# Routing of a mixture of experts: counts and places by other matmuls, a first index table for two tiles, gates gathered by token

### What does this kernel compute?

```python
# r, k, v, w: (4, 8, 768, 48); x = attention as (3072, 384)
for t in range(S):
    cur = einsum('bhd,bhe->bhde', u[None] * k[:, :, t], v[:, :, t])
    y[:, :, t] = einsum('bhd,bhde->bhe', r[:, :, t], state + cur)
    state = w[:, :, t, :, None] * state + einsum('bhd,bhe->bhde', k[:, :, t], v[:, :, t])
do_compute = x @ w_skip > 0               # per token
xc = x[do_compute]
logits = xc @ w_gate                      # 8 experts
e_idx = argmax(logits)
p = exp(logits - max); p /= p.sum() + 1e-9
gate_w = p[e_idx]
y[e_idx == e] = gate_w * (relu(xc @ w1[e]) @ w2[e])   # 384 -> 1024 -> 384
x[do_compute] = xc + y
h = x @ w_in                              # 384 -> 2048
out = (h * clip(h + 3, 0, 6) / 6) @ w_out # 2048 -> 384
```

### What was edited?

- Logits are summed in two parts instead of four: the matmuls of pairs of heads accumulate in PSUM, with the weight columns laid out so that two pairs share their nine logit columns.
- VectorE scans the one-hot matrix along the units first; TensorE then sums the counts per expert (`COUNT`) and the rank of each token (`RANK`, two matmuls that accumulate). The counts are rounded up to tiles in integers.
- The tables hold token numbers alone. A first table of four columns (two tiles) is made by 24 matmuls ahead of the full one, and the gathers of the first two tiles take their indices from it directly. The full table follows.
- The gates are transposed on TensorE, copied by ScalarE and stored by token to `gate_by_token` in DRAM. In the expert loop GpSimd gathers a tile's 2 x 128 gate values by the indices in `to_col`, and the gated add waits for them.
- `before` is one more constant, and the last row of `gate_by_token` is set to zero at the start.

```diff
...
                 pool.sem_inc(x, LEAD)
-            for t in (last1, ident[:], linit, ew, bones, u_d, state[0], state[1], zrow[:]):
+            for t in (last1, ident[:], linit, ew, bones, u_d, state[0], state[1], before[:], zrow[:]):
                 nc.gpsimd.memset(t, 0.0).then_inc(consts, 1)
...
                                     base=0, pattern=[[1, P]], channel_multiplier=-1).then_inc(consts, 1)
+            nc.gpsimd.affine_select(out=before[:], in_=before[:], compare_op=ALU.is_gt, fill=-1.0,
+                                    base=0, pattern=[[1, P]], channel_multiplier=-1).then_inc(consts, 1)
...
             pool.dma_start(xa[N:N + 1, :], zrow[:]).then_inc(sc_out, 16)
+            pool.dma_start(gate_by_token[N:N + 1, :], zrow[:, 0:1]).then_inc(gate_zero, 16)
...
-            def gather():
+            def gather(at):
                 for i in range(SB):
                     pool.indirect_dma_start(out=xg[:, i, :], out_offset=None, in_=xa[:, :],
-                                            in_offset=bass.IndirectOffsetOnAxis(ap=from_col[i][:], axis=0)).then_inc(xg_in, 16)
-
-            pool.wait_ge(tables, 1)
+                                            in_offset=bass.IndirectOffsetOnAxis(ap=at[i], axis=0)).then_inc(xg_in, 16)
+
             for s in range(RAW):
...
             pool.wait_ge(sc_out, 16)
-            columns(from_col, 0)
-            pool.wait_ge(cols_done, SB)
-            gather()
+            pool.wait_ge(tables0, 1)
+            gather([idx_first[:, i:i + 1] for i in range(SB)])
             ready(pool, keep_done, 0)
             ready(pool, gx_done, 0)
-            columns(from_col, 1)
-            pool.wait_ge(cols_done, 2 * SB)
-            gather()
+            gather([idx_first[:, SB + i:SB + i + 1] for i in range(SB)])
+            pool.wait_ge(tables, 1)
+            pool.wait_ge(gate_out, 16)
+            pool.wait_ge(gate_zero, 16)
             with pool.Fori(0, tiles) as t:
...
                 columns(from_col, t + 2)
-                pool.wait_ge(cols_done, t * (2 * SB) + 3 * SB)
+                pool.wait_ge(cols_done, t * (2 * SB) + SB)
                 pool.sem_inc(turns, 1)
-                gather()
+                gather([x[:] for x in from_col])
                 pool.wait_ge(sc_out, t * (16 * SB) + 16)
                 pool.sem_inc(turns, 1)
+                pool.wait_ge(gate_in, t * (16 * SB))
+                pool.sem_inc(turns, 1)
                 columns(to_col, t)
-                pool.wait_ge(cols_done, t * (2 * SB) + 4 * SB)
+                pool.wait_ge(cols_done, t * (2 * SB) + 2 * SB)
                 pool.sem_inc(turns, 1)
+                for i in range(SB):
+                    pool.indirect_dma_start(out=gate_col[i][:], out_offset=None, in_=gate_by_token[:, :],
+                                            in_offset=bass.IndirectOffsetOnAxis(ap=to_col[i][:], axis=0)).then_inc(gate_in, 16)
                 ready(pool, yg_done, t * SB + (SB - 1))
...
+            flat = "p a b -> p (a b)"
+            link(nc.vector.memset(reset, 1.0))
+            link(nc.vector.memset(reset[:, :, 0:1], 0.0))
             ready(dve, log_done, UNITS - 1)
-            lg = logits[:, :, 0:E]
-            flat = "p a b -> p (a b)"
-            link(nc.vector.tensor_reduce(logits[:], lparts[:].rearrange("p n (a g) -> p n g a", a=PAIRS), X, ALU.add))
+            lg, skip = logits[:, :, 0:E], logits[:, :, E]
+            link(nc.vector.tensor_tensor(logits[:], lparts[:, :, 0, :], lparts[:, :, 1, :], ALU.add))
             link(nc.vector.tensor_reduce(top, lg, X, ALU.max))
...
-            link(nc.vector.tensor_scalar(oneh, dif, 0.0, None, ALU.is_equal))
-            link(nc.vector.tensor_tensor(pref, oneh, along(prio[:], UNITS, E), ALU.mult))
+            link(nc.vector.scalar_tensor_tensor(out=pref, in0=dif, scalar=0.0, in1=along(prio[:], UNITS, E),
+                                                op0=ALU.is_equal, op1=ALU.mult))
             link(nc.vector.tensor_reduce(slot, pref, X, ALU.max))
-            link(nc.vector.tensor_tensor(oneh, down(slot, UNITS, E), along(prio[:], UNITS, E), ALU.is_equal))
-            link(nc.vector.tensor_scalar(act01, logits[:, :, E], 0.0, None, ALU.is_gt))
-            link(nc.vector.tensor_tensor(oneh, oneh, down(act01, UNITS, E), ALU.mult), oneh_done)
-
+            link(nc.vector.scalar_tensor_tensor(out=pick, in0=skip, scalar=0.0, in1=slot, op0=ALU.is_gt, op1=ALU.mult))
+            link(nc.vector.tensor_tensor(oneh, down(prio[:], E, UNITS), along(pick, E, UNITS), ALU.is_equal))
+            link(nc.vector.tensor_tensor_scan(cumt.rearrange(flat), reset.rearrange(flat), oneh.rearrange(flat), 0.0,
+                                              ALU.mult, ALU.add), oneh_done)
+
+            link(nc.vector.tensor_scalar(far, skip, 0.0, FAR, ALU.is_le, ALU.mult))
             dve.wait_ge(ex_done, 1)
...
             link(nc.vector.tensor_scalar(gate, gate, 1e-9, None, ALU.add))
-            link(nc.vector.reciprocal(gate, gate))
-            link(nc.vector.tensor_copy(gate_hi[:], gate))
-            link(nc.vector.tensor_tensor(gate_lo, gate, gate_hi[:].bitcast(F32), ALU.subtract))
-
-            link(nc.vector.memset(reset, 1.0))
-            link(nc.vector.memset(reset[:, :, 0:1], 0.0))
-            dve.wait_ge(cnt_done, 1)
-            link(nc.vector.tensor_copy(tot, TOT.rearrange("p (i e) -> p e i", e=E)))
-            link(nc.vector.tensor_tensor_scan(cumt.rearrange(flat), reset.rearrange(flat), tot.rearrange(flat), 0.0,
-                                              ALU.mult, ALU.add))
-
-            link(nc.vector.tensor_tensor(cmp, cumt[:, :, UNITS - 1:UNITS].to_broadcast([P, E, UNITS]),
-                                         along(step_sl[:], E, UNITS), ALU.is_gt))
-            link(nc.vector.reduce_sum(ntile, cmp, X))
-            link(nc.vector.tensor_tensor_scan(tend, ones[:, 0:E], ntile, 0.0, ALU.mult, ALU.add))
-
-            link(nc.vector.tensor_tensor(ecmp, down(iota_p[:, 0:COLS], COLS, E - 1), along(tend[:, 0:E - 1], COLS, E - 1),
-                                         ALU.is_ge))
+
+            dve.wait_ge(count_done, 1)
+            link(nc.vector.tensor_scalar(up_i, COUNT, float(SL - 1), None, ALU.add))
+            link(nc.vector.tensor_scalar(room_i, up_i, 8, 8, ALU.arith_shift_right, ALU.logical_shift_left))
+            link(nc.vector.tensor_copy(room, room_i))
+            link(nc.vector.tensor_tensor_scan(tend, ones[:, 0:E], room, 0.0, ALU.mult, ALU.add))
+            link(nc.vector.tensor_tensor(tbase, tend, room, ALU.subtract))
+            link(nc.vector.tensor_tensor(ecmp, down(step_sl[:, 0:TILES + 2], TILES + 2, E - 1),
+                                         along(tend[:, 0:E - 1], TILES + 2, E - 1), ALU.is_ge))
             link(nc.vector.reduce_sum(esum, ecmp, X))
             link(nc.vector.tensor_copy(etab[:], esum[0:1, :]))
-            link(nc.vector.tensor_scalar(ntiles[:], tend[0:1, E - 1:E], 1.0, None, ALU.max), plan)
-            link(nc.vector.tensor_tensor(tbase, tend, ntile, ALU.subtract))
-
-            link(nc.vector.tensor_tensor(cumt, cumt, tot, ALU.subtract))
-            link(nc.vector.tensor_scalar(tbase, tbase, float(SL), None, ALU.mult))
-            link(nc.vector.tensor_tensor(cumt, cumt, down(tbase, E, UNITS), ALU.add))
-            link(nc.vector.tensor_tensor(pref, CNT.rearrange("p (i e) -> p i e", e=E),
-                                         cumt.rearrange("p e i -> p i e"), ALU.add))
-            link(nc.vector.tensor_tensor(pref, pref, oneh, ALU.mult))
-            link(nc.vector.reduce_sum(slot, pref, X))
-
-            link(nc.vector.tensor_scalar(act01, act01, -FAR, FAR, ALU.mult, ALU.add))
-            link(nc.vector.tensor_tensor(slot_i, slot, act01, ALU.add))
+            link(nc.vector.tensor_scalar(ntiles[:], tend[0:1, E - 1:E], 1.0 / SL, 1.0, ALU.mult, ALU.max), plan)
+            link(nc.vector.reciprocal(gate, gate), gate_done)
+
+            dve.wait_ge(rank_done, 1)
+            link(nc.vector.tensor_tensor(place, RANK.rearrange("p (e i) -> p e i", e=E), down(tbase, E, UNITS), ALU.add))
+            link(nc.vector.tensor_tensor(place, place, oneh, ALU.mult))
+            link(nc.vector.reduce_sum(slot, place.rearrange("p e i -> p i e"), X))
+            link(nc.vector.tensor_tensor(slot_i, slot, far, ALU.add))
             link(nc.vector.tensor_scalar(pos_i, slot_i, P - 1, None, ALU.bitwise_and))
             link(nc.vector.tensor_scalar(til_i, slot_i, 7, None, ALU.arith_shift_right))
-            link(nc.vector.tensor_copy(pos_f, pos_i))
-            link(nc.vector.tensor_copy(til_f, til_i))
-            link(nc.vector.tensor_tensor(til_oh, down(til_f, UNITS, COLS), along(iota_p[:, 0:COLS], UNITS, COLS),
+            link(nc.vector.tensor_tensor(first_oh, down(til_i, UNITS, FIRST), along(iota_p[:, 0:FIRST], UNITS, FIRST),
                                          ALU.is_equal))
```

(150 more changed lines are left out.)

### What did one profiled run look like?

How to read it: one execution, slowest core, us unless ns; L and a number is a source line. 1 busy time by engine, 2 the same in 40 slices (tenths; PEclk the granted TensorE clock), 3 DMA queues, 4 the chain that set the end, 5 groups by cost and what they waited for, 6 DMA issues and landing times.

```text
span 776.4 us, 13482 instructions
## 1 busy us (share of the span) xinstructions
PE 704.6 (91%) x4842; PEld 651.8 (84%) x4842; DVE 429.1 (55%) x625; ACT 298.8 (38%) x546; POOL 115.1 (15%) x144
## 2 busy tenths in 40 slices
PE   2999898962599999984999999999999999999997
PEld 1988787862599999983989899999989999999986
DVE  5899998977476776673654433333343333334332
ACT  0434344421255555552543333333333333334322
POOL 6233444300322223331000000000000000000000
PEclk9999999985699999997999999999999999999999
DMA  8787777114355665643440200110020011001001
GB/s 336 267 290 278 279 276 271 63 62 162 122 198 208 228 234 207 226 149 128 117 127 2 81 0 0 42 39 0 0 81 0 0 37 44 0 0 41 1 1 41
DMA packets 27816, 90.06 MB, mean 116 GB/s; under 512 B 3590, under 2 KB 15914, under 8 KB 22544
## 3 DMA queue, kind: packets, MB, share of 16 engines
q1 hardware_dynamic: 18000, 74.03, 27.0%
q10 hardware_dynamic: 7456, 9.46, 3.4%
q0 software_dynamic: 2336, 6.26, 2.3%
HBM read 73.25 MB, written 17.30 MB: 117 GB/s over the span
## 4 chain that ended last, share of the span: by engine, by line
PE 74%; DVE 5%; DMA 1%; issue 1%; POOL 0%; ACT 0%; POOLq 0%; DVEq 0%; SPq 0%
PE psum L991 23%; PE psum L990 23%; PE psum L989 23%; PE psum L1024 1%; PE psum L985 1%; PE psum L942 1%; DVE attention L549 1%; PE psum L973 1%; DVE attention L531 1%; DMA experts<-xa_dram,from_col 1%; DMA last<-xb_dram 1%; DVE attention L540 0%; PE psum L952 0%; DMA xb_dram<-experts,to_col 0%; DVE logits L606 0%
## 5 line engine op out<-in xcount | busy, mean ns | idle before, releaser
L731 DVE SCALAR_TENSOR_TENSOR last<-last,psum 128x512 f32<-128x512 f32 x96 | 65.9, 687 | 163.0 <-ACT last L857 163.0
L989 PE MATMUL psum<-wm_hi,g_hi 128*128 128x384 f32 x384 | 129.6, 338 | 0.0
L991 PE MATMUL psum<-wm_hi,g_lo 128*128 128x384 f32 x384 | 129.5, 337 | 0.0
L857 ACT ACTIVATE last<-psum,three 128x512 f32<-128x512 f32 x96 | 66.3, 690 | 163.2 <-PE psum L991 163.2
L990 PE MATMUL psum<-wm_lo,g_hi 128*128 128x384 f32 x384 | 128.9, 336 | 0.0
L989 PE MATMUL psum<-xT_hi,wm_hi 128*128 128x512 f32 x288 | 112.3, 390 | 1.6 <-DVE xT_lo L716 1.6
L991 PE MATMUL psum<-xT_hi,wm_lo 128*128 128x512 f32 x288 | 113.7, 395 | 0.0
L990 PE MATMUL psum<-xT_lo,wm_hi 128*128 128x512 f32 x288 | 113.5, 394 | 0.0
L735 DVE TENSOR_TENSOR g_lo<-last,g_hi 128x512 fp32r<-128x512 f32 x96 | 66.5, 693 | 67.3 <-PE psum L991 53.6
L860 ACT CAST g_hi<-last 128x512 fp32r<-128x512 f32 x96 | 59.7, 622 | 74.6 <-DVE last L731 74.6
L989 PEld LDWEIGHTS psum<-wm_hi,g_hi 128*128 128x128 f32 x384 | 72.2, 188 | 3.7
(11 more groups left out here) (135 smaller groups left out, 1131.7 us busy)
## 6 DMA issues: line engine op xcount, KB each, us to landing
experts<-w_in_dram SPq DMA_DIRECT2D x17, 1536.0 KB, 6.7
attention<-wrkv_dram SPq DMA_DIRECT2D x24, 1024.0 KB, 5.5
attention<-wrkv_dram SPq DMA_DIRECT2D x24, 260.0 KB, 2.9
last<-wm_in_dram SPq DMA_DIRECT2D x16, 384.0 KB, 3.2
xa_dram<-attention ACTq DMA_DIRECT2D x24, 192.0 KB, 2.8
xb_dram<-attention ACTq DMA_DIRECT2D x24, 192.0 KB, 3.0
last<-xb_dram SPq DMA_DIRECT2D x6, 768.0 KB, 5.4
out_dram<-last SPq DMA_DIRECT2D x6, 768.0 KB, 3.9
```

Of the source, the lines that this page charges most:

```text
L731: nc.vector.scalar_tensor_tensor(out=g6[i], in0=rel[i], scalar=6.0, in1=FP[i], op0=ALU.min, op1=ALU.mult).then_inc(g6_done, 1)
L857: nc.scalar.activation(rel[i], FP[i], ACT.Relu, bias=three[:, 0:1]).then_inc(rel_done, 1)
L989: pe.matmul(dst, a_hi, b_hi, start=first, stop=False)
L991: return pe.matmul(dst, a_lo, b_hi, start=False, stop=last)
```

### How long did it take before?

| what | before |
|---|---|
| median of 3 runs | 778.5 us (777.31 to 779.78) |
| the profiled execution | 778.19 us, span 776.4 us |
| TensorE busy | 704.6 us (91%) |
| VectorE, ScalarE, GpSimd busy | 429.1, 298.8, 115.1 us |
| last unit's logits copied / first expert matmul starts | 168.59 us / 204.36 us |
| TensorE busy from 170 to 204 us | 8.54 us, granted clock 0.51 |
| TensorE busy from 232 to 380 us | 135.00 of 148 us, granted clock 0.97 |
| one expert tile, gated add to gated add (242.06 to 259.68 us) | 17.62 us |
| weight halves for the next tile ready / next gated add | 256.29 us / 259.68 us |

### What did the forecast say?

TensorE bounds the expert loop, waiting on routing before it and the last scatter after; -10.5 + 1.1 + 1.5 + 5.3 = -2.6 us, or +2.6 at a midway landing; a point between, 778 us, range 772.5 to 785.5.

### What happened to the run time?

Run time went up by 2.1%.

The kernel with the change takes 794.32 us (793.62 to 795.28, 4 runs) beside 778.27 us before (777.31 to 779.78, 4 runs): ratio 1.0206, interval 1.019 to 1.0221. It is slower by 2%, above the stated range of 772.5 to 785.5 us, and above the 787 us of the strongest slower case.

A forecast was written before the change was run, and what follows sets the result against it.

The forecast's parts named there:

- the strongest slower case: In the expert loop, gate gathers land in 5.5 us beside the shifted weight load: 787 us; slower overall had chance 0.31.
- The front: Routing chain between attention and experts, up to the first row gather: shorter, gather leaves 10.5 us sooner, at about 184.5.
- The start: Kernel's start: one more constant and one more store on GpSimd cost about 1.1 us.
- The wait: Expert loop: VectorE waits for two late gate gathers before the gated add, which starts at 247.3 instead of 242.06 us.
- the sum for the tiles: Expert loop: late add costs TensorE 0.5 us in about three of eight tiles, 1.5 us in all.
- a medium landing: Expert loop: gate gathers land in 4.1 us, midway; tiles cost 5.4, the end 6.6, net +2.6 us.
- The end: End of the expert loop: the last add's delay of 5.3 us adds in full to TensorE's 11.4 us wait.

### Why was the prediction wrong?

The main cause: GpSimd asks for the gates of a tile only behind the row gathers for a later tile, when the gated add is already due, and VectorE stands still until they land. With the add no longer waiting for them, but all gathers still issued, the kernel took 770.64 us in place of 794.32; with the gathers moved to the front of GpSimd's loop body, and the wait kept, 770.54 us. Either is below the 779.18 us of the kernel before in the same rounds.

**The front was right in its mechanism, and exact by luck.** The forecast had the first row gather at about 184.5 us; it left at 184.62. But the forecast chain, from the logits' sum at 168.63 us to the gather, was 15.9 us long, and the measured one 16.67; the sum happened to start 0.68 us sooner in this execution, at 167.95. In four further kernels, which differ from the changed one only in the expert loop, the chain took 16.7 us too and the gather left between 185.06 and 185.75 us. The first expert matmul came at 193.75 us in place of 204.36, in those four between 193.97 and 194.66, so the front gives 9.7 to 10.6 us. With the gate gathers taken out the kernel took 768.59 us beside 779.18, so this gain reaches the end.

**The start does not show at the end of the attention stage.** 1.1 us were forecast for one more constant and store. TensorE's first matmul did come 1.02 us later (10.65 us in place of 9.63). The last logits were ready at 167.84 us, 0.75 sooner than before, but in those four kernels, with the same attention stage, between 168.29 and 168.97, beside 168.59 before: executions differ by as much as the 1.1 us, so neither a loss nor a gain is shown.

**The wait was found, and its place in time too.** The forecast had the gated add start some 5 us late. In the first tile it started 24.71 us after the first expert matmul, in place of 20.09, so 4.6 us late. The second gate gather had left 2.94 us before it, which is near the 2.8 us that the scatters took to land and that the forecast used:

```profile
215.52 0.95 POOL L523 DMA_INDIRECT gate_col<-gate_dram,to_col  x1 [0.31 <-issue]
218.46 1.14 DVE L721 SCALAR_TENSOR_TENSOR experts<-psum,gate_col,experts 128x384 f32<-128x384 f32 x2 [8.54 <-DMA gate_col<-gate_dram,to_col]
...
360.95 1.14 DVE L721 SCALAR_TENSOR_TENSOR experts<-psum,gate_col,experts 128x384 f32<-128x384 f32 x2 [5.84 <-DMA gate_col<-gate_dram,to_col]
```

The last of these lines is the gated add of the last tile.

**The step that failed is the sum for the tiles.** It held the rest of the loop where it was, saw 12.8 us of VectorE work behind a late add, and charged TensorE 0.5 us in three of eight tiles, 1.5 us in all (5.4 at a medium landing, 9.6 at 5.5 us). Measured were 19.9 us: the add came every 20.36 us on average in place of 17.62 (142.49 us from the first to the last, seven tiles), and TensorE waited behind it in the middle of six of the eight tiles. The 12.8 us were not what failed: VectorE's work behind the late add took 11.33 us when it ran without a stop (280.72 to 292.05 us), which by the forecast's own working would have cost less still. What failed is that the rest was held in place. The late add moves what the next gates hang on, and the loop runs at a slower pace. One tile of the changed kernel, in order of time from five engines' timelines (SPq issues the weight loads):

```profile
284.11 1.00 POOL L528 DMA_INDIRECT xb_dram<-experts,to_col  x1 [0.30 <-issue]
285.09 0.73 POOL L487 COPY from_col<-idx_tab 128x1 uint32 x2
286.68 1.33 POOL L491 DMA_INDIRECT experts<-xa_dram,from_col  x1 [0.86 <-POOL from_col L487]
287.32 0.34 SPq L386 DMA_DIRECT2D experts<-w_in_dram  x1
288.57 3.48 DVE L697 TENSOR_TENSOR w_lo<-experts,w_hi 128x1024 fp32r<-128x1024 f32 x3
292.23 0.34 SPq L382 DMA_DIRECT2D experts<-w_in_dram  x1
293.03 0.97 POOL L523 DMA_INDIRECT gate_col<-gate_dram,to_col  x1 [0.81 <-POOL to_col L487]
294.31 0.95 POOL L523 DMA_INDIRECT gate_col<-gate_dram,to_col  x1 [0.30 <-issue]
294.33 0.83 ACT L853 CAST w_hi<-experts 128x768 fp32r<-128x768 f32 x1 [9.69 <-DMA experts<-w_in_dram]
304.45 0.41 PE L1020 MATMUL psum<-w_hi,h_hi 128*128 128x384 f32 x1 [2.62 <-DVE h_lo L711]
```

and the piece that follows in the chain of work that ended last (start us, us, what):

```profile
294.31 7.15 DMA gate_col<-gate_dram,to_col
```

Three things are to be seen in this tile, none of which the sum held.

- The weight loads are late. SyncE may issue them only when VectorE has split the weights before (287.32 and 292.23 us), and VectorE was held up by the last add. ScalarE waits 9.69 us for the second weights, and the gates, asked for at 293.03 and 294.31, land beside the load, 7.15 us after the second issue by the chain above; the add starts at 301.69. With the later weight loads cut to 256 and 192 KB the gates landed in 2.4 us (median) in place of 5.7, and the excess on TensorE fell from 19.9 to 6.4 us, in one execution. The Trainium skill, "DMA: Bandwidth & Descriptors", section "Queues, rings and completion order", states that each DMA engine takes turns between the queues, a packet at a time; the landing times here fit that, 2.4 beside 5.7 us, but the order of the packets was not looked at.
- GpSimd is held up. The copy of `to_col` that takes 0.32 us in the kernel before took 2.96 us here, from 289.26 to 292.22, and ended right after VectorE's weight split (288.57 to 292.05). Before the change this split was over when GpSimd came to `to_col`. The Trainium skill, "SBUF — State Buffer", section "SBUF: two separate sides", says that a VectorE operation with two SBUF inputs and a GpSimd operation that reads SBUF exclude each other; the trace agrees with 2.6 us of delay. In seven of the eight tiles one of GpSimd's copies or gather issues is stretched to about 3 us beside VectorE's weight split. With the small weight loads it is so in seven tiles too, and the excess there was 6.4 us, so without the large loads the hold-ups make no more than that; their share was not measured by itself.
- TensorE stops elsewhere than forecast. The sum had it wait for the low halves of the next tile's first weights; those waits came to 0.9 us. It waited 13.9 us in mid-tile for `h_lo`, which VectorE makes right behind the add (304.45 above). Its clock suffered as well: twice, after waits of 2.62 and 3.15 us, the granted clock was 0.50 (1.2 GHz) for 3.4 us, which by an estimate (half of 6.8 us) is 3.4 of the 5.1 us by which the matmuls ran longer.

**The end was mis-sized the other way.** The delay of the last add was to cost 5.3 us; it cost 3.85. The gates did not land faster than the 2.8 us of the forecast (3.36). But the second gather of the last tile left at 357.37 us, only 0.27 us after the add would have been due (0.43 us after TensorE's end at 356.67, as before the change), where the forecast had 2.4 us: TensorE's end was itself late by then. The 3.85 us then came in full on top of the wait for the last layer's rows (15.3 us in place of 11.4).

Of the measured +15.4 us of span, then, -10.6 is the front, +19.9 the tiles (14.8 us of gaps and 5.1 of longer matmuls), +3.9 the last add, and +2.2 a slower start of the last layer (below).

### What carries over to other kernels?

A fetch whose indices are known early belongs ahead of the other work in the issuing engine's loop: with the same gathers the kernel took 794.32 us with them behind the row gathers and 770.54 with them at the front of the loop body. When a change makes an in-order engine wait in a loop, price the wait by following everything that it releases (here the weight loads and the next row gathers) round the loop until the pattern repeats; a single tile with the rest held in place gave 1.5 us for 19.9. The landing time to use for a small transfer is the one that it has beside the transfers that the delay will push on top of it.

### What did the runs show that was not expected?

In this trace GpSimd stayed out as long as VectorE's weight splits followed one another. The two copies of `to_col` at 289.3 us, by the view of their source line (ns: min/median/max):

```profile
L487 POOL COPY to_col<-idx_tab x2: 175/1504/2833, 289.3 to 292.1; 128x1 uint32 x2
```

The first took 2,833 ns and the second 175. The first began during the first of three splits, which follow one another from 288.57 to 292.05 us, and ended after the last of them: it did not get in between.

TensorE's granted clock at the start of the last layer differs between kernels. In its first 4 us of matmuls it was 1.00 (2.4 GHz) before the change and 0.50 (1.2 GHz) after; it was 0.50 also without the gate gathers, and 1.00 with the small weight loads. TensorE had stood idle for 11.4, 15.3, 10.6 and 19.5 us ahead of the transposes, so the length of the idle time does not order them. The kernel with the gate gathers first shows it best: it stood idle for the same 11.4 us as the kernel before, and had 0.50. The last layer took 413.19 and 413.14 us where the clock was full, 415.40 and 416.09 where it was not. What decides it stays open.
